# Attention and the first four expert steps issued in a written-out order of single steps

### What is the reference?

```python
# attention: q, k, v are (4, 8, 576, 64), fp32; blocks of 64 rows attend only to themselves
scores = (q_c @ k_c.T) / 8                    # per batch, head and block of 64
attn = softmax(scores)
x = (attn @ v_c) laid out as (2304, 512)      # tokens x model

# mixture of experts, w1 (8, 512, 1024), w2 (8, 1024, 512)
P = exp(x @ w_gate - max); 8 times: normalize rows, normalize columns, scale
x = sum over e of P[:, e] * (relu(x @ w1[e]) @ w2[e])

# maxout, three (512, 768) and one (768, 512)
h = maximum(x @ m_w1, x @ m_w2, x @ m_w3)
out = h @ m_wout
```

### What was edited?

The list `order` of attention and the fill is no longer computed. It is written out word by word in `FIRST`, and `entry` turns each word into a step: `q3` is tile 3, `m0.5` product 5 of up 0, `c0.11` and `lo0.11` a corner of it, `d1.4` a tile of a down, `tT10`, `hT10`, `lT10` the operands. The loads become words too: `lq`, `lk`, `lv` (rows of a tile), `lg` (the gate weights), `load1.u` and `load2.n` (weights), and SyncE issues them where they stand. The steps are the same ones as before, the 18 filler matmuls of the `x` words included; their order differs. `sum_x` waits for attention's output ahead of `T3` also, as `T3` can now stand ahead of `T1`. What follows up 3 is not touched.

```diff
--- before.py
+++ after.py
@@ -263,51 +263,37 @@
             what = {"t": "xt", "h": "xh", "l": "xl"}
             return [(what[x[0]], i, x[1:-1], int(x[-1])) for x in steps.split()]
 
-        order = [(stage[0], int(stage[1])) for stage in
-                 "q0 k0 x1 q1 x1 s0 k1 e0 x2 q2 n0 s1 k2 e1 n1 x5 t0 s2 e2 n2 v0 t1 x4 g0 v1 x1 t2 q3 x2 g1 v2 k3 x2".split()]
-
-        def turn(m):
...
-        for m in range(TPC + 1, 8):
-            for part in turn(m):
-                order += part
-            if m < TPC + 1 + TPC:
-                order += operands(0, "hA{0} lA{0}".format(m - TPC - 1))
-            if m == 6:
-                order += [("w1a", 0), ("w1s", 0)]
-        parts = turn(8)
-        order += [("g", 3), ("v", 4)] + operands(0, "tT10 tT20") + [("t", 5)] + parts[0] + parts[1] + parts[2] \
-            + operands(0, "tT11 tT21 hT10 hT11 hT20 hT21 h220 h221 l220 l221 lT10 lT11") + [("g", 4), ("v", 5)] + parts[4] \
-            + operands(0, "tT12 hT12 tT22 hT22 h222 lT12 lT20 lT21") + [("m", 0, 1)] + parts[6] + operands(0, "lT22 l222")
-
-        fill = [x for s in range(EARLY_STEPS) for x in (expert_step(s, [(s - 1, t) for t in TILES]) if s else first_step()[1:])]
-        pe_units = sum(x[0] in "md" for x in fill)
-        turns = [part for m in range(9, NT + 5) for part in turn(m)]
-        slots = sum(bool(part) and part[0][0] in "qgkts" for part in turns) - 2
...
-        later = [operands(0, x) for x in ("tT30 tT31 tT32 hT30 hT31 hT32", "tT40 tT41 tT42 lT30 lT31 lT32", "hT40 hT41 hT42", "lT40 lT41 lT42")]
-        for part in turns:
-            order += part + (later.pop(0) if later and part and part[0][0] in "eqks" else [])
-            if part and part[0][0] in "qgkts":
-                order += fill_some()
-        order += fill
+        FIRST = """
+            x2 lg0 lq0 q0 lk0 k0 s0 lq1 q1 lk1 lq2 e0 k1 q2 n0 s1 lk2 lk3 load1.0 lv0 k2 lq3 s2 x2 t0 e1 lk4 e2 k3 lq4 lv1 x1 x2
+            q3 v0 n1 lq5 n2 k4 w1a0 s3 q4 lv2 t1 e3 n3 t2 lk5 g0 lq6 lk6 v1 s4 g1 lq7 w1s0 q5 e4 k5 n4 v2 q6 lv3 hA2 k6 s5 lk7 g2
+            lA2 hA1 q7 t3 lq8 e5 s6 tT30 v3 x1 k7 t4 lv4 x5 lA1 tT10 n5 lk8 e6 lv5 tT20 n6 s7 hT20 tT11 hT10 lk9 lq9 load2.0 g3 v4
+            lk10 hA0 tT21 t5 q8 tT40 hT11 h221 lq10 g4 lA0 k8 v5 k9 tT12 tT32 lT11 tT31 hT12 lv6 m0.1 w2.0 m0.2 hT40 g5 lT10 lT20
+            lq11 lk11 tT22 lT12 hT21 l221 tT42 q9 hT22 lT22 hT32 lq12 s8 x4 t6 k10 lv7 hT42 tT41 lT21 lT40 lT42 h222 e7 hT41 x1
+            h220 c0.11 m0.5 l220 hT30 hT31 load1.1 lk12 l222 lq13 q10 n7 m0.6 s9 lv8 v6 m0.3 t7 lT41 c0.12 lT32 s10 lT30 load1.2
+            lT31 lo0.11 lo0.12 g6 v7 k11 m0.7 w1a1 c0.22 g7 q11 w1s1 m0.4 lo0.22 c0.21 e8 lv9 lk13 lo0.21 d0.3 n8 e9 lk14 k12 lv10
+            n9 m1.1 d0.4 m1.5 t8 lv11 m1.2 v8 c1.11 d0.5 m1.6 lo1.11 d0.0 m1.3 w1a2 c1.12 load2.1 m1.7 lv12 t9 w1s2 c1.22 s11 e10
+            d0.1 lq14 load1.3 w2.1 lq15 q12 lo1.12 m1.4 d0.2 lo1.22 c1.21 lo1.21 g8 v9 k13 s12 m2.1 lq16 e11 m2.5 load1.4 m2.2
+            w1a3 load2.2 c2.11 n10 m2.6 lq17 q13 m2.3 c2.12 n11 k14 d1.3 m2.7 lo2.11 q14 c2.22 d1.4 w1s3 lv13 t10 g9 s13 w2.2 d1.5
+            lk15 lv14 m2.4 v10 q15 lk16 e12 load2.3 c2.21 lo2.12 lk17 d1.0 lo2.22 n12 lo2.21 g10 t11 d1.1 lv15 k15 w1a4 s14 v11
+            k16 d1.2 t12 e13 s15 g11 n13 e14 q16 v12 n14 m3.1 e15 q17 m3.5 m3.2 c3.11 m3.6 t13 m3.3 s16 w2.3 g12 v13 lo3.11 t14
+            n15 load2.4 d2.3 e16 g13 c3.12 k17 v14 lv16 d2.4 lv17 s17 t15 m3.7 g14 v15 load1.5 n16 e17 d2.5 g15 t16 n17 w1s4 c3.22
+            d2.0 v16 lo3.12 m3.4 c3.21 t17 lo3.22 d2.1 g16 lo3.21 v17 d2.2 g17 load2.5 load1.6
+        """
+
+        def entry(word):
+            if word[:2] in ("tT", "hA", "hT", "h2", "lA", "lT", "l2"):
+                return ("x" + word[0], 0, word[1:-1], int(word[-1]))
+            kind = next(k for k in ("load1", "load2", "w1a", "w1s", "w2", "lq", "lk", "lv", "lg", "lo", *"qktsenvgxmcd") if word.startswith(k))
+            rest = word[len(kind):].lstrip(".").split(".")
+            if kind in ("c", "lo"):
+                return (kind, int(rest[0]), rest[1])
+            return (kind, *(int(n) for n in rest))
+
+        order = [entry(word) for word in FIRST.split()]
...
@@ -558,22 +544,13 @@
 
         @block.sync
         def _(sp):
-            def load_rows(src, rows, depth, sems, m):
+            def load_rows(name, m):
+                src, rows, depth, sems, used = {"q": (q_v, rows_q, 3, q_landed, qt_done), "k": (k_v, rows_k, 3, k_landed, kt_done),
+                                                "v": (v_v, rows_v, 4, v_landed, av_done)}[name]
+                if m >= depth:
+                    sp.wait_ge(used, m - depth + 1)
                 for part, b, tokens in tile_parts(m):
                     sp.dma_start(rows[part, m % depth, :, :], src[b, tokens]).then_inc(sems[m % depth], DMA)
-
-            def load_qk(m):
-                if m >= 3:
-                    sp.wait_ge(qt_done, m - 2)
-                load_rows(q_v, rows_q, 3, q_landed, m)
-                if m >= 3:
-                    sp.wait_ge(kt_done, m - 2)
-                load_rows(k_v, rows_k, 3, k_landed, m)
-
-            def load_v(m):
-                if m >= 4:
-                    sp.wait_ge(av_done, m - 3)
-                load_rows(v_v, rows_v, 4, v_landed, m)
 
             def load_w1(u):
                 if u > LAST_U:
@@ -609,32 +586,11 @@
                 sp.wait_ge(acc_done, out_count(b, t))
                 sp.dma_start(out_v[b * TPB + t], tile_row(b, t)).then_inc(stored, DMA)
 
-            load_qk(0)
-            load_qk(1)
-            load_v(0)
-            load_qk(2)
-            load_v(1)
-            sp.dma_start(wg[:, :, :], w_gate.rearrange("(k p) e -> p k e", p=P)).then_inc(wg_landed, DMA)
-            load_qk(3)
-            load_v(2)
-            load_qk(4)
-            load_v(3)
             for x in order:
-                if x[0] == "q" and x[1] >= 4:
-                    m = x[1]
-                    if m + 1 < NT:
-                        load_qk(m + 1)
-                    if m == 4:
-                        load_w1(0)
-                    load_v(m)
-                    if m == 5:
-                        load_w2(0)
-                    elif m == 6:
-                        load_w1(1)
-                    elif m == 8:
-                        load_w1(2)
-                    elif m == 9:
-                        load_w2(1)
+                if x[0] in ("lq", "lk", "lv"):
+                    load_rows(x[0][1], x[1])
+                elif x[0] == "lg":
+                    sp.dma_start(wg[:, :, :], w_gate.rearrange("(k p) e -> p k e", p=P)).then_inc(wg_landed, DMA)
                 elif x[0] == "g" and x[1] >= FIRST_TILES:
                     spill_x(x[1])
                 elif x[0] == "load1":
@@ -879,16 +835,16 @@
 
             def sum_x(x):
                 _, i, name, part = x
-                if name == "T1":
-                    if i == 0:
-                        dve.wait_ge(x_copied, TPC + part + 1)
-                    elif i % 2:
+                if i == 0 and name in ("T1", "T3"):
+                    dve.wait_ge(x_copied, TPC + part + 1)
+                elif i and name == "T1":
+                    if i % 2:
                         dve.wait_ge(b12_copied, copy_number[i // 2, TPC + part])
                     else:
                         dve.wait_ge(xr_landed, i // 2 * DMA)
                     if i >= 3:
                         dve.wait_ge(stored, (i - 1) // 2 * TPB * DMA)
-                elif name in ("T2", "T4"):
+                if name in ("T2", "T4"):
                     dve.wait_ge(t_ready, t_number["xt", i, "T1" if name == "T2" else "T2", part])
                 if i % 2:
```

### What does the profiler show before the change?

How to read it: one execution, slowest core, us unless ns; L and a number is a source line. 1 busy time by engine, 2 the same in 40 slices (tenths; PEclk the granted TensorE clock), 3 DMA queues, 4 the chain that set the end, 5 groups by cost and what they waited for, 6 DMA issues and landing times.

```text
span 1925.7 us, 28967 instructions
## 1 busy us (share of the span) xinstructions
PE 1889.9 (98%) x10603; PEld 1694.7 (88%) x10603; DVE 1067.3 (55%) x1766; ACT 797.4 (41%) x1442; POOL 1221.1 (63%) x1228
## 2 busy tenths in 40 slices
PE   8899999999999999999999999999999999999999
PEld 7788888888888988888898889898888888888898
DVE  4555775555555675555555555666555555555555
ACT  5543334433344453343333333544333333333442
POOL 3544567666666787666666666597666666666673
PEclk9899999999999999999999999999999999999999
DMA  9452222222222313222222222222222222222210
GB/s 214 111 138 67 66 77 77 67 66 66 66 66 77 97 63 93 66 66 66 66 66 69 74 76 68 88 66 89 74 76 68 67 66 66 66 66 66 77 44 34
DMA packets 159644, 146.59 MB, mean 76 GB/s; under 512 B 60944, under 2 KB 130064, under 8 KB 159248
## 3 DMA queue, kind: packets, MB, share of 16 engines
q1 hardware_dynamic: 159504, 144.74, 25.5%
HBM read 136.86 MB, written 7.86 MB: 75 GB/s over the span
## 4 chain that ended last, share of the span: by engine, by line
PE 90%; DVE 3%; POOL 3%; ACT 1%; issue 1%; SPq 1%; DMA 0%; DVEq 0%; ACTq 0%; POOLq 0%
PE banks L1170 15%; PE banks L1171 15%; PE banks L1172 15%; PE banks L1194 14%; PE banks L1193 14%; PE banks L1192 14%; SPq L563 1%; POOL w1c L691 1%; DVE xc L903 1%; PE banks L1103 1%; DVE t_sum L898 1%; PE banks L1126 1%; ACT xc L778 0%; PE banks L1118 0%; PE banks L1090 0%
## 5 line engine op out<-in xcount | busy, mean ns | idle before, releaser
L989 DVE SCALAR_TENSOR_TENSOR acc<-banks,prob,acc 128x512 f32<-128x512 f32 x507 | 380.6, 751 | 518.5 <-PE banks L1194 518.4
L1170 PE MATMUL banks<-xc,w1c 128*128 128x384 f32 x1594 | 542.9, 341 | 13.7 <-DVEq L1047 6.1
L1171 PE MATMUL banks<-xc,w1c 128*128 128x384 f32 x1594 | 537.7, 337 | 0.0
L1172 PE MATMUL banks<-xc,w1c 128*128 128x384 f32 x1594 | 536.4, 336 | 0.0
L691 POOL TENSOR_TENSOR w1c<-w_sum,w1c 128x512 fp32r<-128x512 f32 x246 | 319.7, 1321 | 325.0 <-ACT w1c L754 325.0
L1192 PE MATMUL banks<-w2c,h_sb 128*128 128x512 f32 x1260 | 496.2, 394 | 5.3 <-POOL w2c L697 3.0
L1194 PE MATMUL banks<-w2c,h_sb 128*128 128x512 f32 x1260 | 498.0, 395 | 0.0
L1193 PE MATMUL banks<-w2c,h_sb 128*128 128x512 f32 x1260 | 496.6, 394 | 0.0
L804 ACT ACTIVATE h_sb<-banks 128x384 fp32r<-128x384 f32 x384 | 189.1, 492 | 691.3 <-DVE banks L921 238.6
L697 POOL TENSOR_TENSOR w2c<-raw,w2c 128x512 fp32r<-128x512 f32 x210 | 267.2, 1294 | 225.1 <-ACT w2c L760 225.1
L1170 PEld LDWEIGHTS banks<-xc,w1c 128*128 128x128 f32 x1594 | 299.8, 188 | 56.7 <-issue 12.6
(11 more groups left out here) (102 smaller groups left out, 1723.2 us busy)
## 6 DMA issues: line engine op xcount, KB each, us to landing
raw<-in_moe_w SPq DMA_DIRECT2D x219, 512.0 KB, 4.2
raw<-in_moe_w_out SPq DMA_DIRECT2D x9, 512.0 KB, 3.8
out<-acc SPq DMA_DIRECT2D x18, 256.0 KB, 2.0
rows_q<-in_q SPq DMA_DIRECT2D x16, 256.0 KB, 5.2
rows_k<-in_k SPq DMA_DIRECT2D x16, 256.0 KB, 5.4
rows_v<-in_v SPq DMA_DIRECT2D x16, 256.0 KB, 4.8
x_dram<-x_ring SPq DMA_DIRECT2D x12, 256.0 KB, 3.3
xr<-x_dram SPq DMA_DIRECT2D x2, 1536.0 KB, 6.4
```

The source lines that it names most:

```text
L989: ins = nc.vector.scalar_tensor_tensor(row, y, prob[:, m, e:e + 1], row, ALU.mult, ALU.add)
L1170: nc.tensor.matmul(dst, w_hi, xs[:, kt, HI, :], start=opens and kt == 0, stop=False, skip_group_check=True)
L1171: nc.tensor.matmul(dst, w_hi, xs[:, kt, LO, :], start=False, stop=False, skip_group_check=True)
L1172: last = nc.tensor.matmul(dst, w_lo, xs[:, kt, HI, :], start=False, stop=kt == 1, skip_group_check=True)
```

### How long did it take before?

| | before |
|---|---|
| time, median of 3 runs | 1932.39 us (1931.43 to 1933.94) |
| profiled execution: its time, its span | 1927.82 us, 1925.7 us |
| TensorE busy | 1889.9 us, 98% of the span |
| VectorE, ScalarE, GpSimd busy | 1067.3, 797.4, 1221.1 us (55%, 41%, 63%) |
| mean granted clock of TensorE | 0.996 of full speed |
| chain of waits that ended last | PE 90%, DVE 3%, POOL 3%, ACT, issue and SyncE's queue 1% each |

### Did it help?

Faster: a run takes 1.1% less time than it did.

The kernel takes 1909.74 us (median of 4 runs, 1907.42 to 1910.52) against 1932.52 us before (1931.43 to 1933.94): 22.8 us less. The ratio of the two is estimated at 0.989 with a 95% interval of 0.9877 to 0.9903 (the medians alone give 0.988).

The account below looks back on a forecast made before the run. TensorE was taken as the bound, busy 98% of the span. Start-up idle time (15.3 us) and reduced clock (some 5 us), less perhaps 2 us kept, put about 18 us at stake; half back, 9 us, gave 1923.5 us, range 1913 to 1934.

Parts of the forecast that it names:

- TensorE bounds the kernel and only idle time and reduced clock at the start could be won: First four 20 us stages: TensorE, busy 98% of the span, has 15.3 us idle and some 5 us of reduced clock.
- the forecast that it stays: Behind up 3: the time there was to stay the same, with nothing added to TensorE.
- About half of the 18 us back: At the start: of about 18 us at stake, the new order was expected to win back about half, 9 us.
- Late rows and late evictions: Sources of start-up idle time: late rows of q 4.1 us, late evictions 3.0 us, late normalized probabilities 2.0 us.
- The spreading of the operands: First up's operands spread from tile 6 on, T3 and T4 moved among them; part of the expected 9 us.
- VectorE's crowding between 40 and 60 us: VectorE busy 16.00 us there, operand sums and low parts ahead of attention's steps; 6.74 us in the stage before.
- The way to the slower side: At the start: early weight loads and preparation double waits for rows and probabilities, costing 6 us, 1938.5 us; slower had chance 0.16.

### Why was the prediction wrong?

The direction and the place were right, the size was not: 1923.5 us was forecast, 9 us less than before, with 1913 us as the lower bound. 1909.7 us came, 22.8 us less.

**That TensorE bounds the kernel and only idle time and reduced clock at the start could be won** held in the main. All engines do the same work. Of the 17.2 us by which the two profiled spans differ, the first 80 us give 9.5 us of idle time (15.26 to 5.73 us) and 5.3 us of clock, and the stages from 80 to 160 us, which the forecast left out, another 1.6 us of idle time. What follows up 3 took 1755.8 us before and 1757.8 us after in the two traces, near the forecast that it stays.

**"About half of the 18 us back" is the step that failed.** It was a guess at how much an order can repair, with no row behind it. Between the two profiled executions the change was worth 17.3 us, nearly all of the 18. From 20 to 80 us practically all idle time went, 11.6 us of 12.4, and all the lost clock (5.3 us), though the first 20 us became 2.05 us worse. The other 5.5 us of the 22.8 lie in the record that was read: that execution of the kernel before took 1927.8 us where the median is 1932.5, and the one after 1910.5 where it is 1909.7. In the former up 0's first product began at 45.6 us; in three other traces with the same loads and the same steps up to there it began at 48.0 to 49.6 us. By these four the sum was made from a start that was some 2 to 4 us better than usual, and gave the new order so much less to win. The waits for loaded rows differ between these traces.

**Late rows and late evictions were named as the sources**, and they were the visible ends of a longer chain. In the chain of waits before, up to 62 us, the time runs through GpSimd, VectorE and ScalarE: 7.2 us of weight preparation on GpSimd ahead of a normalization, then sums and high parts of operands and the next weights ahead of an eviction. After, TensorE itself forms this chain. Taking one link out won nothing: with the transpose of tile 9's `k` moved ahead of the operands alone the kernel took 1932.3 us, as before, since a wait of 3.0 us was replaced by three of 4.5 us together, all for evictions or copies by ScalarE.

**The spreading of the operands was given as the reason.** For T3 and T4 alone it is none: with these put one by one where the new order has them, in the old order otherwise, the kernel took 1935.7 us, 3.9 us more than before, as one of them then came 3.8 us too late. The other operands were never spread by themselves. Nor did VectorE's crowding between 40 and 60 us, the reason behind it, have to go: it is busy for 15.17 us there after the change, 16.00 before, and TensorE is idle for 0.69 us in place of 6.59.

**The way to the slower side** was that weights put early double the waits for rows and probabilities. In that form it did not come. With the whole change the rows wait fell from 4.1 us (q) to 1.3 us (k), and no wait for probabilities is left on TensorE, although GpSimd prepares up 0's weights earlier. The new loads with the old steps did make the kernel slower, 1938.6 us, by luck the very figure that was given for that side. But there TensorE's waits for rows were 3.1 us, less than before, and those for probabilities 3.4 us (2.0 before). More came from weights: 5.6 us behind up 1's, which were loaded later than the old steps want them, and 3.9 us behind the sums of up 0's.

**The main cause of the outcome is that loads, attention's steps and the weights' preparation are placed to fit each other, with fewer products dealt while up 0's operands are still being made.** The runs show it in sequence: written-out loads, and written-out steps up to up 0's first product with the old order of steps behind, took 1926.5 us, 5.3 us less than before; with the two steps that prepare up 1's weights also put behind products 3 and 7, which cut ScalarE's wait for their load from 5.1 to 1.6 us, 1920.0 us; with six products in place of some twelve dealt to the first 14 attention steps, too, 1913.3 us. That is 18.0 of the 22.8 us; all three runs also leave out five of the fillers, ten matmuls that took 1.12 us in the trace after, and up to that much of the 18.0 may be theirs. The parts do not add up when taken alone: the slower pace in the old kernel gave 1929.6 us, not clearly different from before, and 6.7 us on top of the others; the loads alone cost 6.7 us, and taking them away from the new order costs 12.6 us, as ScalarE then stands 5.9 us on up 0's weights and TensorE 3.7 us behind it, beside its waits for rows. The new order behind the first product, alone, gave 7.4 us.

A page bears on why one link alone is worth nothing. The Trainium skill ("PSUM — Partial Sum Buffer", section "Engine vs sequencer instructions") says that the queues of ScalarE, VectorE and GpSimd are strictly first in, first out. The traces agree: with the new loads and the old order behind the first product ScalarE stood 5.1 us on a weight load, with VectorE standing 6.7 us and TensorE 5.7 us behind steps of it whose own inputs had nothing to do with that load.

What stays open: the last 3.6 us between 1913.3 us and the whole change, which the intervals do not part and which the traces put mostly behind 80 us; how much the five missing fillers make; and which single moves ahead of the first product carry the gain there. For that stretch only the steps as a whole and the loads as a whole were exchanged.

### What carries over to other kernels?

Where several engines walk one list, a step's place is paid for in every queue that it enters, so read the chain of waits in order of time and not the longest wait of the bottleneck engine: here the wait named an eviction, and the chain named weight preparation and operand sums on two other engines. Move loads, preparation and consumers together; the loads moved alone cost 6.7 us, where the whole gave 22.8 us. And look at several executions before taking a start-up stretch from one trace as the amount that can be won.

### What did the runs show of the hardware?

Idle time at the start was in part paid for twice. After some stalls TensorE's granted clock fell toward half, and the work behind them ran slower. In the kernel before, TensorE waited 1.2 us twice between 48.6 and 52.4 us, and 3.0 us up to 58.4 us:

```profile
48.00:52.00 4.00, 1.90 (x10) 1.34 (x10) 3.03 (x8) 3.44 (x10) 1.90 (x3) 1.00 0.81 178
52.00:56.00 4.00, 3.12 (x10) 2.32 (x10) 3.96 (x6) 0.90 (x3) 3.42 (x5) 0.57 0.77 167
56.00:60.00 4.00, 1.56 (x7) 1.56 (x8) 2.95 (x8) 3.81 (x11) 2.84 (x4) 0.50 0.00 0
60.00:64.00 4.00, 4.00 (x42) 3.50 (x42) 1.29 (x3) 2.18 (x4) 4.00 (x5) 0.65 0.01 2
```

The columns are the stretch, its length, the busy time (and count) of TensorE's matmuls and weight loads, of VectorE, ScalarE and GpSimd, then the granted clock, the transfers' share and GB/s. From 48 to 52 us TensorE was busy for 1.90 of 4 us at full clock; in the next 4 us the mean clock was 0.57, in the 4 us behind them 0.50, the lower of its two levels (1.2 GHz of 2.4), and it was 0.65 still in the stretch in which TensorE was busy throughout. The matmuls of an up's product followed each other every 0.32 us there, and every 0.17 us at the clock of 1.00. With the loads tied to `q` under the new steps the stage from 20 to 40 us had a mean of 0.66. The Trainium skill ("TensorE: Matmul & The Clock Gate", section "What's actually happening") says that the clock is gated by how busy the engine was of late, and the rows from 48 to 64 us agree. Nothing of this is seen in the first 160 us after the change, where the clock is 1.00 throughout. That holds for its first 20 us too, with TensorE idle for 4.95 us of them, so not every loss of time at the start is paid for twice.
